# Attention scores with the low-by-low product left out and the high-q by low-k product of two heads in the two row halves of TensorE

### What does this kernel compute?

```python
def _attn_ref(q, k, v, w1, b1, w2):      # q, k, v: (4, 8, 576, 64), float32
    scores = 1.0 / np.sqrt(D) * np.matmul(q, k.transpose(0, 1, 3, 2))
    ...
    scores = scores + bias.transpose(2, 0, 1)[None, :, :, :]
    scores = scores - np.max(scores, axis=-1, keepdims=True)
    attn = np.exp(scores)
    attn = attn / (np.sum(attn, axis=-1, keepdims=True) + 1e-09)
    return np.matmul(attn, v)

def reference(...):
    attn_out = _attn_ref(**attn_kwargs)
    x = attn_out.transpose(0, 2, 1, 3).reshape(B * S, H * D)
    x = _moe_ref(x=x, **moe_kwargs)       # x @ w_in, leaky gate, @ w_out
    return _moe2_ref(x=x, **moe2_kwargs)  # 8 experts, 32 slots
```

### What does the change do?

The product of the two remainders is left out for the eight full tiles and the tail. A full tile now has, for each half of the keys, a full-height matmul of `q_st` with `k_hi` (both parts of q) and a half-height one (64 rows) of the high part of q with `k_lo`. Head A's operands of the half-height pass lie in rows 0 to 63 and head B's in rows 64 to 127; for that `k_lo` has one copy of k's remainder in place of two, and a new tensor `q_b` holds head B's high part of q in the lower half. The two tiles of a pair are scored together: four full-height matmuls, then four half-height ones that alternate between head A and head B, and both tiles are announced (`scored`) at the end. VectorE waits for both. The tail tile keeps full-height matmuls, with zero padding in the unused rows. One of the two buffers of `q_b` lies in the memory of `x_lo`, which is used later. GpSimd makes the operands in seven operations in place of four.

```diff
--- before.py
+++ after.py
@@ -59,6 +59,10 @@
 HALVES = 2
 HALF_COLS = (2 * P, 2 * P + TAIL)
 NMAX_RING = 5
+B_HIGH_COLS = 4 * P + 2 * P
+A_PADDED, B_PADDED = slice(4 * P, 5 * P), slice(5 * P, 6 * P)
+LOW_STEPS = 2
+B_STEPS = 3
 
 MLP_CHUNK = 384
 CHUNKS = TOKENS // MLP_CHUNK
@@ -261,14 +265,16 @@
 class AttentionInputs:
 
 
-    def __init__(self, nc, ctx, memory):
+    def __init__(self, nc, ctx, memory, whole):
         sb = lambda name, shape, dt=F32: memory.enter_context(nc.sbuf_tensor(name, shape, dt))
         sem = lambda name: ctx.enter_context(nc.semaphore(name))
         self.qk_raw = [sb(f"qk_raw{k}", [P, QK_COLS]) for k in range(2)]
         self.v = [sb(f"v{k}", [P, V_BLOCKS, HEAD_DIM]) for k in range(2)]
         self.q_st = [sb(f"q_st{k}", [P, Q_COLS], F32R) for k in range(2)]
         self.k_hi = [sb(f"k_hi{k}", [P, 2, SEQ], F32R) for k in range(2)]
-        self.k_lo = [sb(f"k_lo{k}", [P, 2, SEQ], F32R) for k in range(2)]
+        self.k_lo = [sb(f"k_lo{k}", [P, SEQ], F32R)[:] for k in range(2)]
+        late = whole.x_lo[:].rearrange("p a n -> p (a n)")[:, 0:B_HIGH_COLS]
+        self.q_b = [late, sb("q_b", [P, B_HIGH_COLS], F32R)[:]]
         self.sign = sb("sign", [P, 1])
         self.bias = sb("bias", [P, TILES, 2, HALF])
         self.sign_set = sem("sign_set")
@@ -276,7 +282,8 @@
         self.v_in = [sem(f"v_in{k}") for k in range(2)]
         self.bias_in = [sem(f"bias_in{t}") for t in range(PAIRS + 1)]
         self.q_hi_made, self.q_made = sem("q_hi_made"), sem("q_made")
-        self.k_hi_made, self.k_made = sem("k_hi_made"), sem("k_made")
+        self.k_hi_made = sem("k_hi_made")
+        self.pad_zeroed, self.k_low_made, self.q_b_made = sem("pad_zeroed"), sem("k_low_made"), sem("q_b_made")
 
 
 def load_bias_pair(sp, ak, bias_flat, hp, t):
@@ -299,25 +306,42 @@
     pool.wait_ge(keep.sign_set, 1)
     pool.memset(keep.sign[HEAD_DIM:P, :], 1.0).then_inc(keep.sign_set, 1)
     pool.wait_ge(keep.sign_set, 2)
+    for j in range(2):
+        pool.memset(keep.q_b[j][:, 4 * P:B_HIGH_COLS].bitcast(F32), 0.0).then_inc(keep.pad_zeroed, 1)
+    pool.wait_ge(keep.pad_zeroed, 2)
 
 
 def split_qk(pool, keep, u):
 
     j = u % 2
+    a, b = slice(0, HEAD_DIM), slice(HEAD_DIM, P)
+    raw, q_b, k_lo = keep.qk_raw[j], keep.q_b[j], keep.k_lo[j]
+    k_a, k_b = (raw[:, Q_COLS + SEQ * x:Q_COLS + SEQ * (x + 1)] for x in range(2))
+
     pool.wait_ge(keep.qk_in[j], 16 * (u // 2 + 1))
-    k_raw = keep.qk_raw[j][:, Q_COLS:QK_COLS]
-    k_hi, k_lo = (k[j][:].rearrange("p x a -> p (x a)") for k in (keep.k_hi, keep.k_lo))
-    pool.tensor_scalar(keep.q_st[j][:], keep.qk_raw[j][:, 0:Q_COLS], keep.sign[:], 1.0, ALU.mult,
+    pool.tensor_scalar(keep.q_st[j][:], raw[:, 0:Q_COLS], keep.sign[:], 1.0, ALU.mult,
                        ALU.mult).then_inc(keep.q_hi_made, 1)
-    pool.tensor_scalar(k_hi, k_raw, 1.0, 1.0, ALU.mult, ALU.mult).then_inc(keep.k_hi_made, 1)
+    pool.tensor_scalar(keep.k_hi[j][:].rearrange("p x a -> p (x a)"), raw[:, Q_COLS:QK_COLS], 1.0, 1.0, ALU.mult,
+                       ALU.mult).then_inc(keep.k_hi_made, 1)
     pool.wait_ge(keep.k_hi_made, u + 1)
-    pool.tensor_tensor(k_lo, k_raw, k_hi.bitcast(F32), ALU.subtract).then_inc(keep.k_made, 1)
-
+    pool.tensor_tensor(k_lo[a, :], k_a[a], keep.k_hi[j][a, 0, :].bitcast(F32),
+                       ALU.subtract).then_inc(keep.k_low_made, 1)
+    pool.wait_ge(keep.k_low_made, LOW_STEPS * u + 1)
+    pool.tensor_tensor(k_lo[b, :], k_b[b], keep.k_hi[j][b, 1, :].bitcast(F32),
+                       ALU.subtract).then_inc(keep.k_low_made, 1)
+    pool.wait_ge(keep.k_low_made, LOW_STEPS * (u + 1))
+    pool.tensor_scalar(q_b[b, 0:4 * P], raw[b, Q_TAIL_B + TAIL:Q_COLS], -1.0, 1.0, ALU.mult,
+                       ALU.mult).then_inc(keep.q_b_made, 1)
+    pool.wait_ge(keep.q_b_made, B_STEPS * u + 1)
+    pool.tensor_scalar(q_b[b, 5 * P + TAIL:6 * P], raw[b, Q_TAIL_B:Q_TAIL_B + TAIL], -1.0, 1.0, ALU.mult,
+                       ALU.mult).then_inc(keep.q_b_made, 1)
+    pool.wait_ge(keep.q_b_made, B_STEPS * u + 2)
+    pool.tensor_scalar(q_b[a, 4 * P:4 * P + TAIL], raw[a, 4 * P:SEQ], -1.0, 1.0, ALU.mult,
+                       ALU.mult).then_inc(keep.q_b_made, 1)
+    pool.wait_ge(keep.q_b_made, B_STEPS * (u + 1))
     pool.wait_ge(keep.q_hi_made, u + 1)
-    pool.wait_ge(keep.k_made, u + 1)
-    q_low = keep.q_st[j][HEAD_DIM:P, :]
-    pool.tensor_tensor(q_low, q_low.bitcast(F32), keep.qk_raw[j][HEAD_DIM:P, 0:Q_COLS],
-                       ALU.subtract).then_inc(keep.q_made, 1)
+    q_low = keep.q_st[j][b, :]
+    pool.tensor_tensor(q_low, q_low.bitcast(F32), raw[b, 0:Q_COLS], ALU.subtract).then_inc(keep.q_made, 1)
     pool.wait_ge(keep.q_made, u + 1)
 
 
@@ -610,7 +634,6 @@
         for u in range(UNITS):
             hp, b = divmod(u, BATCH)
             if u + 2 < UNITS:
-                sp.wait_ge(ak.k_made, u + 1)
                 sp.wait_ge(ak.q_made, u + 1)
                 sp.dma_start(ak.qk_raw[u % 2][:], d.qk[u + 2]).then_inc(ak.qk_in[u % 2], 16)
             reload = b == BATCH - 1 and hp + 1 < HEAD_PAIRS
@@ -634,37 +657,48 @@
                 for t in range(1, PAIRS + 1):
                     sp.wait_ge(self.maxed, TILES * u + min(2 * t + 2, TILES))
                     load_bias_pair(sp, ak, d.bias, hp + 1, t)
-        sp.wait_ge(ak.k_made, UNITS)
         sp.wait_ge(ak.q_made, UNITS)
         weights.load_out(sp, d.w_out, 0)
         store_inverses(UNITS - 1)
         inverses_wait(UNITS)
 
     def tensor_step(self, pe, keep, ak, u, p):
-        def score(s):
-            n = TILES * u + s
-            j = u % 2
-            if s == 0:
+        def score_pair(p):
+
+            n, j = TILES * u + 2 * p, u % 2
+            if p == 0:
                 pe.wait_ge(ak.q_made, u + 1)
-                pe.wait_ge(ak.k_made, u + 1)
+                pe.wait_ge(ak.k_low_made, LOW_STEPS * (u + 1))
+            for x in range(2):
+                when(pe, self.maxed, n + x - 1)
+                first = (Q_TAIL_B + TAIL) * x + P * p
+                for half in range(2):
+                    pe.matmul(self.scores[(n + x) % 2][:, half, 0:HALF], ak.q_st[j][:, first:first + P],
+                              ak.k_hi[j][:, x, HALF * half:HALF * (half + 1)], start=True, stop=False)
+            for half in range(2):
+                for x, high in ((0, ak.q_st[j]), (1, ak.q_b[j])):
+                    own = slice(HEAD_DIM * x, HEAD_DIM * (x + 1))
+                    last = pe.matmul(self.scores[(n + x) % 2][:, half, 0:HALF], high[own, P * p:P * (p + 1)],
+                                     ak.k_lo[j][own, HALF * half:HALF * (half + 1)], start=False, stop=True)
+                    if half == 1:
+                        last.then_inc(self.scored, 1)
+
+        def score_tail():
+            n, j = TILES * u + TAIL_TILE, u % 2
             when(pe, self.maxed, n - 1)
             for half in range(2):
-                if s < TAIL_TILE:
-                    x = s % 2
-                    first = (Q_TAIL_B + TAIL) * x + P * (s // 2)
-                    cols = slice(HALF * half, HALF * (half + 1))
-                    terms = [(first, x, cols, slice(0, HALF))]
+                terms = [(0, slice(HALF * half, HALF * (half + 1)), slice(0, HALF))]
+                if half == 0:
+                    terms += [(1, slice(TAIL, TAIL + HALF), slice(0, HALF))]
                 else:
-                    terms = [(4 * P, 0, slice(HALF * half, HALF * (half + 1)), slice(0, HALF))]
-                    if half == 0:
-                        terms += [(4 * P + TAIL, 1, slice(TAIL, TAIL + HALF), slice(0, HALF))]
-                    else:
-                        terms += [(4 * P + TAIL, 1, slice(TAIL + HALF, SEQ), slice(0, HALF - TAIL)),
-                                  (4 * P + TAIL, 1, slice(0, TAIL), slice(HALF - TAIL, HALF))]
-                parts = [(*term, part[j]) for term in terms for part in (ak.k_hi, ak.k_lo)]
-                for i, (first, x, cols, place, part) in enumerate(parts):
-                    last = pe.matmul(self.scores[n % 2][:, half, place], ak.q_st[j][:, first:first + P],
-                                     part[:, x, cols], start=i == 0, stop=i == len(parts) - 1)
+                    terms += [(1, slice(TAIL + HALF, SEQ), slice(0, HALF - TAIL)), (1, slice(0, TAIL), slice(HALF - TAIL, HALF))]
+                parts = []
+                for x, cols, place in terms:
+                    first = 4 * P + TAIL * x
+                    parts.append((place, ak.q_st[j][:, first:first + P], ak.k_hi[j][:, x, cols]))
+                    parts.append((place, ak.q_b[j][:, (A_PADDED, B_PADDED)[x]], ak.k_lo[j][:, cols]))
+                for i, (place, high, part) in enumerate(parts):
+                    last = pe.matmul(self.scores[n % 2][:, half, place], high, part, start=i == 0, stop=i == len(parts) - 1)
             last.then_inc(self.scored, 1)
 
         def turn(u, s):
@@ -712,8 +746,7 @@
         if u == 0 and p == 0:
```

(9 more changed lines are left out.)

### What does the profiler show before the change?

The page is one execution under the profiler, slowest core; times in us unless marked ns, Lnnn a source line. Parts: engine busy times, 40 slices in busy tenths (PEclk is TensorE's granted clock), DMA queues, the critical chain, the costliest instruction groups (busy, mean ns, idle before and its releaser), DMA issues. The chain is left out here.

```text
span 848.7 us, 13355 instructions
## 1 busy us (share of the span) xinstructions
PE 806.7 (95%) x5116; PEld 616.6 (73%) x5116; DVE 474.2 (56%) x935; ACT 330.0 (39%) x654; POOL 146.9 (17%) x76
## 2 busy tenths in 40 slices
PE   6998999999999999999999999999999999996776
PEld 1224777777777777789999999899899899963233
DVE  6887667666766688577543443444443444444113
ACT  5887656655666567333211211211111111143113
POOL 0510454345434550010100100100010000000000
PEclk9999999999999999999999999999999999997997
DMA  6997825235324421150100010010000036750999
GB/s 172 366 333 241 323 102 172 94 127 159 114 92 165 163 54 67 50 174 1 38 0 1 12 27 1 1 37 1 1 1 1 1 98 220 279 197 1 331 355 330
DMA packets 55863, 104.01 MB, mean 123 GB/s; under 512 B 6584, under 2 KB 22840, under 8 KB 53752
## 3 DMA queue, kind: packets, MB, share of 16 engines
q1 hardware_dynamic: 55800, 103.15, 36.7%
HBM read 87.73 MB, written 15.41 MB: 122 GB/s over the span
## 5 line engine op out<-in xcount | busy, mean ns | idle before, releaser
L960 ACT ACTIVATE g_hi<-g 128x384 fp32r<-128x384 f32 x96 | 50.4, 525 | 302.3 <-DVE g L925 302.3
L921 DVE TENSOR_SCALAR neg<-h,alpha 128x384 f32<-128x384 f32 x96 | 59.3, 618 | 181.5 <-PE h L886 181.5
L886 PE MATMUL h<-x_hi,w_in_hi 128*128 128x384 f32 x384 | 129.7, 338 | 0.9 <-DVE nmax L743 0.9
L886 PE MATMUL h<-x_hi,w_in_lo 128*128 128x384 f32 x384 | 129.1, 336 | 0.0
L886 PE MATMUL h<-x_lo,w_in_hi 128*128 128x384 f32 x384 | 129.0, 336 | 0.0
L792 ACT ACTIVATE prob<-prob,nmax 128x576 f32<-128x576 f32 x128 | 98.4, 769 | 58.3 <-DVE nmax L743 58.0
L901 PE MATMUL y<-w_out_hi,g_hi 128*128 128x512 f32 x288 | 112.8, 392 | 0.6 <-DVE g_lo L931 0.6
L901 PE MATMUL y<-w_out_lo,g_hi 128*128 128x512 f32 x288 | 112.1, 389 | 0.0
L901 PE MATMUL y<-w_out_hi,g_lo 128*128 128x512 f32 x288 | 112.1, 389 | 0.0
L743 DVE CUSTOM_DVE_ANT_0 prob<-scores,bias 128x576 f32<-128x576 f32 x128 | 93.0, 755 | 30.4 <-PE scores L666 23.6
L666 PE MATMUL scores<-k_hi,q_st 128*128 128x288 f32 x336 | 98.1, 317 | 5.4 <-DVE nmax L743 4.6
(11 more groups left out here) (133 smaller groups left out, 1135.5 us busy)
## 6 DMA issues: line engine op xcount, KB each, us to landing
expert_weights<-moe_w_dram SPq DMA_DIRECT2D x24, 1024.0 KB, 7.6
qk_raw<-qk_dram SPq DMA_DIRECT2D x16, 1184.0 KB, 7.2
bias_rows<-out_sb SPq DMA_DIRECT2D x40, 256.0 KB, 4.9
expert_weights<-moe_w_dram SPq DMA_DIRECT2D x16, 512.0 KB, 8.7
x_buf<-table_dram SPq DMA_DIRECT2D x20, 256.0 KB, 4.9
v<-v_dram SPq DMA_DIRECT2D x16, 320.0 KB, 3.0
bias<-bias_rows SPq DMA_DIRECT2D x16, 288.0 KB, 3.6
x_raw<-inverses SPq DMA_DIRECT2D x12, 384.0 KB, 5.0
```

The lines of the kernel that those rows point to most:

```text
L886: last = pe.matmul(self.h[n % 3][:, 0:MLP_CHUNK], weights.in_tile(part, f, kt), x[:, kt, :], start=kt == 0 and x is keep.x_hi and part is ...
L921: dve.tensor_scalar(self.neg[n % 2][:], bank, 0.0, keep.alpha[:, f:f + 1], ALU.min, ALU.mult).then_inc(self.neg_made, 1)
L960: act.activation(self.g_hi[n % 3][:], self.g[n % 2][:], ACT.Copy).then_inc(self.g_hi_made, 1)
```

### How long did it take before?

| | before |
|---|---|
| median of 3 runs | 854.17 us (852.03 to 855.74) |
| span of the profiled execution | 848.7 us |
| TensorE busy | 806.7 us (95%) |
| VectorE busy | 474.2 us (56%) |
| ScalarE busy | 330.0 us (39%) |
| GpSimd busy | 146.9 us (17%) |
| first to last score matmul | 75.4 to 341.5 us |
| score matmuls, by k_hi and by k_lo | 336 and 336 |

### What happened to the run time?

Run time went up by 1.3%.

| | before | after |
|---|---|---|
| median | 854.16 us (852.03 to 855.74) | 864.85 us (861.62 to 865.61) |
| ratio after to before | | 1.0132, 95% interval 1.0100 to 1.0163 |
| span of the profiled execution | 848.7 us | 859.8 us |
| mean granted clock of TensorE in it | 0.985 | 0.984 |
| first score matmul to first matmul of h (MLP) | 75.38 to 342.64 us | 76.60 to 353.59 us |

A forecast was written before the change was run, and what follows sets the result against it. TensorE was taken to bound the kernel where the change acts. 17.1 us saved, less 4.5 for shape changes, 4.3 for the earlier wait and 4 for VectorE's later start, gave 4.3 us: 849.9 us, likeliest 849.5, range 841 to 859.

The forecast's parts named there:

- TensorE as the limit, with GpSimd's added work free: Between 150 and 200 us TensorE is busy 49.15 of 50 us, so its slots count in full; GpSimd's gain doesn't.
- Half-height passes of the two heads side by side: In each pair's scores, four slots become half-height passes taking two: 2 x 0.133 us saved, 17.1 us at most over 64 pairs.
- the weighing's matmuls: Eight matmuls of sums, writing two halves of its bank, end within 1.08 us: cited as side-by-side passes in this kernel.
- A change of shape put at 0.07 us a pair: Inside each pair of score tiles, the new change of shape costs 0.07 us; 64 pairs lose 4.5 us.
- the first score matmul after the weighing: Behind sums, the first score matmul is followed only after 0.23 us instead of 0.13: cited for a shape change's cost.
- The wait for the tail's maximum reached two passes earlier: At a unit's start, where TensorE idles 0.26 us, it reaches the wait two passes earlier: 16 x 0.27 = 4.3 us lost.
- VectorE's later start: At a unit's start VectorE's two passes begin about 0.7 us later, delaying the tail's turn: 0.25 us a unit, 4 us.
- the six slots that the forecast had in mind: A pair's eight score slots: four become half-height passes which, side by side, take only two.
- The plain failure to overlap: Half-height passes don't overlap or weight loads pace them; 17.1 us vanish, waits stay: about 862 us; slower given 0.2.
- the two waits alone: TensorE's earlier wait for the tail's maximum, 4.3 us, and VectorE's later start holding the tail's turn, 4 us.

### Why was the prediction wrong?

The forecast was 849.5 us, between 841 and 859; the kernel takes 864.85 us. The main cause is the price of changing the array between full-height passes (128 rows) and half-height ones (64 rows): 0.32 us a pair of tiles, more than the 0.26 us that the side-by-side passes save. With it the changed kernel lost 0.23 us a unit, 3.7 us over 16 units, on the passes from which 12.6 us were expected (17.1 less 4.5). It lost another 0.27 us a unit on a longer wait, which the forecast had, and about 2 us in the first unit.

- TensorE as the limit, with GpSimd's added work free: right. TensorE is busy for 48.36 of 50 us in the middle of the attention, at a granted clock of 1.00, while GpSimd has 25.12. A kernel with all of GpSimd's added work, but with full-height passes and the old order in the first pair of each unit, took 17.00 us a unit, against 16.99 before the change.
- Half-height passes of the two heads side by side, two slots of 0.133 us saved a pair, 17.1 us in all: right. The sign it went by, the weighing's matmuls, is of another kind (they halve the array's columns, 128*64, not its rows), but it held. With all of them put in one row half, so that they can't overlap, a unit of four pairs took 18.54 us instead of 17.49, 0.26 us more a pair (16.8 us over 64 pairs).
- A change of shape put at 0.07 us a pair, 4.5 us in all: this is the step that failed. Two kernels whose pairs have the same eight passes in series, one with four of them half-height and one with all full-height, took 18.54 and 17.26 us a unit: 0.32 us a pair, about 20.5 us over 64 pairs. The 0.07 us has no working. The forecast set beside it the first score matmul after the weighing, which is followed after 0.23 us instead of 0.13; that is 0.10 us, and it isn't the mark of a change of shape: behind a mere wait, between equal shapes, the first score matmul is followed after 0.24 us too (206.67 and 206.91 in the trace before). And it was charged once, but a pair has two changes, in and out, and each is paid on both sides. By the timelines the four passes ahead take 0.08 us more, the first couple of half-height passes is followed only after 0.24 us instead of 0.13, the transposes come 0.22 us behind the last couple, and they take 0.06 us more themselves: 0.34 us in all, of which a unit shows 0.32, as a wait of 0.10 us for the exponent in one of its steps goes away. In the trace the weight loads stand still over the change: the transposes' first load, and the half-height group's, start with the pass, not 0.13 us ahead of it. The Trainium skill, page "TensorEngine Tiling (Array Packing)", Key Properties, says "Mode switching requires drain". The trace agrees in that no load runs ahead there; here it costs the 0.32 us. Four more half-height passes put behind the four, with no more changes, cost only 0.26 us a pair, 0.13 us a couple; so it is the change that is paid, not the half-height pass.
- The wait for the tail's maximum reached two passes earlier, 16 x 0.27 = 4.3 us: right. The idle time at a unit's start grew from 0.26 to 0.51 us. The kernel with all passes full-height in the new order took 17.26 us a unit, 0.27 us more than before, and lost all of it again (17.00 us) when only the first pair of each unit went back to the old order, tile by tile.
- VectorE's later start, since both tiles are released together, stopping the transposes, 4 us: wrong in the steady units, whose 0.50 us are used up by the two causes above (0.27 + 0.23). With full-height passes, VectorE's later start kept and the old order back in the first pair, a unit took 17.00 us against 16.99. The term exists one step further: with two full-height passes in place of the four half-height ones, the six slots that the forecast had in mind, TensorE's weight loads waited 0.23 us for the maximum and 0.28 us for the exponent in one step of each unit.
- What the sum left out: the first unit, with no other work between its pairs to cover VectorE. It took 2.5 us more (15.66 to 18.17 us). With full-height passes in the new order it took 17.37 us, 1.7 us more than before, so most of that is the order and the joint release. Part of it is the release alone: with the old order in the first pair TensorE still waited 0.98 us for the first tile's maximum ahead of the second pair, where it had waited 0.44 us.

Put together, the measured terms make -17.1 + 20.5 + 4.3 + 2.0 = 9.7 us (the last is the first unit's 2.5 us less the 0.5 us that every unit loses), where the medians differ by 10.7 us.

The plain failure to overlap was named as the way to the slower side, at about 862 us. That is the two waits alone (4.3 + 4 us); with the forecast's own 4.5 us for the changes, which such passes would pay too, it would have been 867 us. That the time, 864.85 us, lies near both is chance: the passes overlap, and the saving is paid back at the changes.

The sum also shows how little was to be had. With no change of shape at all and six full-height slots a pair (two full-height passes in place of the four half-height ones), TensorE's passes shrink by 4 x 0.267 = 1.07 us a unit, and the unit by 0.30 us (16.99 to 16.69); that kernel took 847.02 us beside 852.19 us. The other 0.77 us went into waits: 0.27 at the unit's start, about 0.5 in the one step with the waits for the maximum and the exponent.

Open: some of the difference between single executions. The profiled one took 861.62 us at a mean granted clock of 0.984, three others 864.47, 865.61 and 865.22 us at 0.975, 0.974 and 0.979; where in them the clock was down was not seen.

### What carries over to other kernels?

Half-height passes in the two row halves pay only in long runs of one shape: here one trip into the shape and back cost 0.32 us, and a couple of 288-column passes saves 0.13 us, so two couples lose; three would save 0.40 us and just about pay, an estimate from these two numbers that no run tried. Count the changes of shape along TensorE's stream, both ways, and gather passes of one shape before packing them. When two tiles are scored together to make that possible, look for the wait that stands in the middle of the pair: the passes moved behind it no longer cover it.

### What did the runs show of the hardware?

- A change between 128-row and 64-row fp32r passes and back cost 0.32 us in all: 18.54 against 17.26 us for a unit of four such trips with the same passes in series. No weight load ran ahead across it: the load queue stood idle for 0.16 us, and the load started with its pass.
- Couples of 64-row passes in the two row halves, 288 columns each, kept a pace of 0.13 us, the pace of one full-height pass, with four half-height weight loads in 0.26 us. This is seen where the half-height group was done twice in a row, behind its first couple.
- TensorE's granted clock fell in the changed kernel's first unit. It went from the full level (2.4 GHz) to half of it (1.2 GHz) for about 3.4 us, worked out from the means of 0.60 and 0.97 over two stretches of 4 us; in the 4 us before, TensorE was busy for 2.25 us, where it had 3.56 us before the change.

```profile
76.00:80.00 4.00, 2.25 (x14) 1.48 (x14) 1.45 (x4) 1.69 (x4) 0.00 (x0) 1.00 0.68 187
80.00:84.00 4.00, 4.00 (x23) 3.28 (x22) 2.31 (x6) 2.55 (x7) 0.00 (x0) 0.60 0.88 267
84.00:88.00 4.00, 3.85 (x30) 3.00 (x30) 3.37 (x9) 2.43 (x6) 0.00 (x0) 0.97 1.00 400
```

Two other kernels fell in the same stretch, that with all half-height passes in one row half (mean 0.69 over 80 to 84 us) and that with the half-height group done twice (0.64). The three with full-height passes alone did not, though in one of them, with the old order in the first pair, TensorE was busy for only 2.27 us from 76 to 80 us. So the little work ahead does not explain the fall by itself, and its cause stays open. About 0.6 us is left for its cost, an estimate: the changed kernel's first unit is 0.8 us longer than that of the kernel with full-height passes in the new order, and 0.23 us of it are the shape's.
